# Two 64-column matmuls per key block, replaced by full-width matmuls with zero-padded values, in an attention and two-layer kernel

### What does this kernel compute?

```python
# attention: batch 4, 8 heads, 576 tokens, head size 64
scores = scale * np.matmul(q, k.transpose(0, 1, 3, 2))
thresh = np.max(scores, axis=-1, keepdims=True) - tau
scores = np.where(scores >= thresh, scores, -1000000000.0)
attn = np.exp(scores - np.max(scores, axis=-1, keepdims=True))
attn = attn / (np.sum(attn, axis=-1, keepdims=True) + 1e-09)
attn_out = np.matmul(attn, v)
x = attn_out.transpose(0, 2, 1, 3).reshape(2304, 512)
# layer 1 (512 -> 2048 -> 512), then layer 2
h = x @ w_in;  x = (h - np.tanh(h)) @ w_out
h = x @ w_in2; out = (h * (1.0 / (1.0 + np.exp(-h)))) @ w_out2
```

### What does the change do?

Each product of a key block was two matmuls, one per head: weights of 64 value columns (128x64), written to that head's 64 partitions of `pv`. Now each head's matmul has weights 128 columns wide and writes all 128 partitions. The values lie in device memory and in `v_all` as [head 0, zeros, head 1], 192 columns per key block; the window for head 0 is [head 0, zeros], that for head 1 [zeros, head 1], and both accumulate into the same `pv`. The last 64 keys of both heads, which stand one above the other in `pR` and were multiplied twice with a zero-padded half each, are now one matmul. A half thus has 9 matmuls instead of 10. They are divided over four pipeline steps (2, 2, 2 and 3) instead of two steps with 2 and 3 key blocks, and the last step of a half is the same as before. `v_all` grows from 640 to 896 columns per buffer.

```diff
--- before.py
+++ after.py
@@ -42,8 +42,9 @@
 L_NORM = L_S + 4
 L_T = L_S + 6
 
-VCOLS = (FULL + 1) * P
-L_PV = {L_S + 15: (0, 0, 2), L_S + 17: (0, 2, 5), L_S + 19: (1, 0, 2), L_S + 21: (1, 2, 5)}
+VCOLS = FULL * 3 * DH + P
+L_PV = {L_S + 14: (0, 0, 2), L_S + 15: (0, 2, 4), L_S + 16: (0, 4, 6), L_S + 17: (0, 6, 9),
+        L_S + 18: (1, 0, 2), L_S + 19: (1, 2, 4), L_S + 20: (1, 4, 6), L_S + 21: (1, 6, 9)}
 L_OUT = {L_S + 18: 0, L_S + 22: 1}
 TAIL = (PAIRS - 1) * TILES + max(L_OUT) + 1
 
@@ -210,10 +211,10 @@
         hid = [ctx.enter_context(nc.psum_tensor(f"hid{u}", [P, CHUNK], F32)) for u in range(HBANKS)]
         acc = [ctx.enter_context(nc.psum_tensor(f"acc{u}", [P, CHUNK], F32)) for u in range(KC)]
 
-        def v_of(u, c, h):
-
-            at = c * P + h * DH
-            return v_all[u][:, at:at + DH]
+        def v_main(u, c, h):
+
+            at = c * 3 * DH + h * DH
+            return v_all[u][:, at:at + P]
 
 
         tau_loaded = sem("tau_loaded")
@@ -658,8 +659,8 @@
                             p = q // TILES
                             u, g = p % 2, PAIRS * B + p
                             cols = slice(a * HALF, (a + 1) * HALF)
-                            keys = [[pT[u][:, h, c, cols] for h in range(2)] for c in range(FULL)]
-                            keys += [[pR[u][:, cols], pR[u][:, cols]]]
+                            todo = [(v_main(u, c, h), pT[u][:, h, c, cols]) for c in range(FULL) for h in range(2)]
+                            todo += [(v_all[u][:, FULL * 3 * DH:], pR[u][:, cols])]
 
                             def need(number):
 
@@ -671,15 +672,13 @@
                                     pe.wait_ge(out_taken, 2 * g + a)
 
                                 need(5 if a == 0 else UNITS - 2)
-                            if i1 == FULL + 1:
+                            if i1 == len(todo):
 
                                 need(UNITS - 3 if a == 0 else UNITS - 1 + (p < PAIRS - 1))
-                            for c in range(i0, i1):
-
-                                for h in range(2):
-                                    last = pe.matmul(pv[h * DH:(h + 1) * DH, 0:HALF], v_of(u, c, h), keys[c][h],
-                                                     start=(c == 0), stop=(c == FULL))
-                            if i1 == FULL + 1:
+                            for i in range(i0, i1):
+                                last = pe.matmul(pv[:, 0:HALF], *todo[i],
+                                                 start=(i == 0), stop=(i == len(todo) - 1))
+                            if i1 == len(todo):
                                 last.then_inc(pv_done, 1)
 
                 for k in ks:
@@ -814,12 +813,13 @@
 
 
     vp = by_pair(v).reshape(BATCH * PAIRS, 2, SEQ, DH)
-    v_main = vp[:, :, :FULL * P].reshape(-1, 2, FULL, P, DH).transpose(3, 0, 2, 1, 4)
+    v_main = np.zeros((P, BATCH * PAIRS, FULL, 3, DH), v.dtype)
+    v_main[:, :, :, 0::2] = vp[:, :, :FULL * P].reshape(-1, 2, FULL, P, DH).transpose(3, 0, 2, 1, 4)
     v_rest = np.zeros((2, DH, BATCH * PAIRS, 2, DH), v.dtype)
     for h in range(2):
         v_rest[h, :, :, h] = vp[:, h, FULL * P:].transpose(1, 0, 2)
-    v_in = np.concatenate([v_main.reshape(P, BATCH * PAIRS, FULL * P),
-                           v_rest.reshape(P, BATCH * PAIRS, P)], axis=2)
+    v_in = np.concatenate([v_main.reshape(P, BATCH * PAIRS, FULL * 3 * DH),
+                           v_rest.reshape(P, BATCH * PAIRS, 2 * DH)], axis=2)
 
     w_in = np.stack([
         np.stack([wi.reshape(KC, P, FT, P).transpose(1, 2, 0, 3).reshape(P, FT, CHUNK),
```

### What does the profiler show before the change?

The page is one execution under the profiler, slowest core; times in us unless marked ns, Lnnn a source line. Parts: engine busy times, 40 slices in busy tenths (PEclk is TensorE's granted clock), DMA queues, the critical chain, the costliest instruction groups (busy, mean ns, idle before and its releaser), DMA issues.

```text
span 1113.2 us, 15403 instructions
## 1 busy us (share of the span) xinstructions
PE 1069.0 (96%) x5808; PEld 875.8 (79%) x5808; DVE 565.9 (51%) x1148; ACT 405.7 (36%) x830; POOL 264.1 (24%) x240
## 2 busy tenths in 40 slices
PE   5899999999999999999999999999999999999998
PEld 3666676767668888888888889888888888888898
DVE  7999999999866643343343334522222222222222
ACT  5888888888852221121111111432111111111111
POOL 2676766666444300000000000354000000000000
PEclk9999999999999999999999999999999999999999
DMA  6142424242133300000000000232100010010010
GB/s 151 43 110 57 108 61 104 64 101 67 51 103 107 95 1 0 2 0 0 0 0 0 0 0 1 59 127 80 37 2 1 0 38 0 0 38 0 0 39 19
DMA packets 15193, 46.37 MB, mean 42 GB/s; under 512 B 2080, under 2 KB 2592, under 8 KB 15136
## 3 DMA queue, kind: packets, MB, share of 16 engines
q1 hardware_dynamic: 15136, 45.62, 14.6%
HBM read 40.89 MB, written 4.72 MB: 41 GB/s over the span
## 4 chain that ended last, share of the span: by engine, by line
PE 77%; DVE 17%; issue 5%; ACT 1%; SPq 0%; DMA 0%; POOL 0%; DVEq 0%; ACTq 0%; POOLq 0%
PE hid L758 35%; PE acc L774 35%; DVE probs L549 8%; DVE stats L565 4%; DVE probs L581 3%; PE scores L715 3%; PE pv L680 3%; PE tps L737 1%; DVE x_lo L602 0%; SPq L278 0%; DVE rowsum_e L558 0%; ACT w_parts L448 0%; DVE rinv L574 0%; DMA q_raw<-q_in 0%; ACT pT L405 0%
## 5 line engine op out<-in xcount | busy, mean ns | idle before, releaser
L758 PE MATMUL hid<-x_hi,w_parts 128*128 128x512 f32 (+1 forms) x1280 | 384.9, 368 | 2.9 <-DVE x_lo L602 2.1
L774 PE MATMUL acc<-g_hi,w_parts 128*128 128x512 f32 (+1 forms) x1280 | 384.1, 368 | 0.0
L758 PEld LDWEIGHTS hid<-x_hi,w_parts 128*128 128x128 f32 x1280 | 234.2, 189 | 44.4 <-DVE x_lo L602 2.2
L774 PEld LDWEIGHTS acc<-g_hi,w_parts 128*128 128x128 f32 x1280 | 234.2, 189 | 39.9
L758 PE MATMUL hid<-x_lo,w_parts 128*128 128x512 f32 (+1 forms) x640 | 235.4, 368 | 0.0
L774 PE MATMUL acc<-g_lo,w_parts 128*128 128x512 f32 (+1 forms) x640 | 235.4, 368 | 0.0
L616 DVE CAST g_hi<-h_act 128x512 fp32r<-128x512 f32 (+1 forms) x160 | 70.0, 438 | 271.2 <-ACT h_act L472 268.4
L372 POOL TENSOR_TENSOR w_parts<-w_raw,w_parts 128x1024 fp32r<-128x1024 f32 x30 | 73.2, 2443 | 398.3 <-ACT w_parts L448 398.3
L611 DVE TENSOR_TENSOR h_act<-hid,h_act 128x512 f32<-128x512 f32 (+1 forms) x80 | 51.0, 638 | 200.9 <-ACT h_act L469 200.9
L469 ACT ACTIVATE h_act<-hid 128x512 f32<-128x512 f32 (+1 forms) x80 | 44.4, 555 | 292.6 <-PE hid L758 292.6
L472 ACT ACTIVATE h_act<-hid 128x512 f32<-128x512 f32 (+1 forms) x80 | 44.4, 555 | 291.4 <-PE hid L758 291.3
(11 more groups left out here) (46 smaller groups left out, 747.0 us busy)
## 6 DMA issues: line engine op xcount, KB each, us to landing
w_raw<-w_in SPq DMA_DIRECT2D x32, 512.0 KB, 3.4
k_raw<-k_in SPq DMA_DIRECT2D x30, 288.0 KB, 4.7
q_raw<-q_in SPq DMA_DIRECT2D x30, 288.0 KB, 5.9
v_all<-v_in SPq DMA_DIRECT2D x16, 320.0 KB, 3.2
out<-xT SPq DMA_DIRECT2D x4, 1024.0 KB, 4.2
k_raw<-k_in SPq DMA_DIRECT2D x4, 144.0 KB, 3.0
q_raw<-q_in SPq DMA_DIRECT2D x4, 144.0 KB, 3.0
out<-xT SPq DMA_DIRECT2D x1, 512.0 KB, 2.9
```

The lines of the kernel that those rows point to most:

```text
L758: last = pe.matmul(hid[f % HBANKS][:, 0:w], a, b[:, kc, 0:w], start=(kc == 0 and i == 0), stop=(kc == KC - 1 and i == 2))
L774: last = pe.matmul(acc[n][:, 0:w], a, b[f % GRING][:, 0:w], start=(f == 0 and i == 0), stop=(f == FT - 1 and i == 2))
```

### How fast was the old version?

| | |
|---|---|
| time, median of 3 runs | 1115.19 us (1114.97 to 1115.6) |
| the profiled execution's own time | 1114.97 us |
| its span | 1113.2 us |
| granted TensorE clock | 1.00 of full speed |
| TensorE matmul busy | 1069.0 us (96%) |
| TensorE weight load busy | 875.8 us (79%) |
| VectorE busy | 565.9 us (51%) |
| ScalarE busy | 405.7 us (36%) |
| GpSimd busy | 264.1 us (24%) |
| products with the values (line 680) | first start 40.6 us, last start 320.0 us |

### What was expected?

The prediction took TensorE to bound the attention stage after the change: 64 us of added product time, less 21 us absorbed by waits and 8 us from width changes, gives +35 us, so 1150 us, range 1138 to 1163.

### What happened to the run time?

New time over old: 1.0181, so slower.

The kernel with the change takes 1135.49 us (median, 1135.19 to 1137.23) against 1115.39 us for the kernel before in the same comparison: 1.0181 of its time, 95% interval 1.0164 to 1.02. It is slower by 20.1 us.

The account below looks back on a forecast made before the run.

Parts of the forecast that it names:

- The larger value loads: Value loads of 448 KB instead of 320: said to have whole pairs of time, so no cost was counted.
- Two half-width matmuls run side by side: Attention products: two heads overlap in the array's column halves, 0.249 us a pair; a full-width piece takes all 0.249 us.
- +64 us of product time: TensorE's products in attention: 4.48 us against 2.49 us, +1.99 us in each of 32 halves.
- 8 us given back at the changes of width: Before the products: about 8 of 10.4 us of idle weight-loader time saved, if caused by changing to half-width weights and back.
- the 1.3 us in a pair: TensorE's slack in each head pair of the attention stage: busy 17.04 us of about 18.36 us.
- TensorE's waits absorb 21 us: Attention stage: TensorE's waits for VectorE's masking, 20.6 us, take up nearly that much of the added product time.
- Spreading over eight steps: Each half product divided over four steps instead of two: said to help fill TensorE's waits, with no size given.
- VectorE's 17.20 us: VectorE's busy time in each head pair of about 18.36 us in the attention stage, read as near its limit.
- the occupation: Net added time from TensorE's longer products in the attention stage: 64 - 21 - 8 = +35 us.

### Why the time rose, and why the prediction missed it

**The outcome.** The kernel went from 1115.4 to 1135.5 us. The main cause is that the full-width matmul gives up the overlap of the two heads: full-width matmuls in the old four steps took 31.3 us more than the kernel before, half-width matmuls in the new eight steps 3.6 us less. It acts in two ways. First, TensorE becomes the bound: with the collision named next taken away by one small GpSimd write in each pair, and every full-width matmul kept, the kernel took 1125.9 us, TensorE busy 18.80 us of each pair's 18.80. That is 10.7 us of the 20.1. Second, in tile 2 of a pair (of nine, numbered 0 to 8) VectorE is now released by TensorE's scores: its maximum starts 0.13 us after they end, where it had started 0.57 us after them before the change. So it runs about 0.08 us later against GpSimd; its statistics operation, a small one between the maximum and the masking, then waits for GpSimd's first subtraction of the keys, 1.45 to 1.46 us instead of 0.22 in 12 pairs, and 1.10 us in one more. Starting that subtraction some 0.14 us later took 9.6 us off. The larger value loads play no part: in the waits from 30 to 370 us no engine waits for `v_all`.

**Two half-width matmuls run side by side: right.** The prediction read this from four open matmuls and pieces that start two at a time. After the change a full-width piece took 0.2425 us where a pair of half-width pieces had taken 0.249. The kernel before, with the same half-width matmuls in an order in which neighbours use the same 64 columns, took 1152.9 us, and its pieces started about 0.24 us apart. The Trainium skill, "TensorEngine Tiling (Array Packing)", Key Properties, states that different tiles can load weights and multiply in parallel; the traces agree, with that 0.249 us for two.

**+64 us of product time: nearly right.** In a block of products, pairs of half-width pieces and single full-width pieces both start 0.2425 us apart; the 0.249 us also holds a first step that is 0.05 us longer before (three steps take 1.19 - 0.41 = 0.78 us before and 1.14 - 0.41 = 0.73 after, in the lines below). So 18 steps replace 10, +1.94 us in each of 32 halves, +62 us.

**8 us given back at the changes of width: the term that failed.** With the collision taken away TensorE was busy 18.80 us in a pair, against 17.04 before: +1.76 us, 28 us in 16 pairs. The prediction had 64 - 8 = 56. So some 34 us, not 8, come back. The prediction had read only the idle time of the weight loader. TensorE's timeline shows a block of products before (transposes, products, then scores):
```profile
210.75 0.66 PE L737 MATMUL tps<-ident,probs 128*128 128x128 f32 x4
211.33 1.19 PE L680 MATMUL pv<-pT,v_all 128*64 128x288 f32 x8
212.35 0.65 PE L680 MATMUL pv<-pR,v_all 128*64 128x288 f32 x4
212.94 0.40 PE L715 MATMUL scores<-k_lo,q_parts 128*128 128x288 f32 x1
213.17 0.29 PE L715 MATMUL scores<-k_hi,q_parts 128*128 128x288 f32 x1
```
and after:
```profile
222.35 0.66 PE L736 MATMUL tps<-ident,probs 128*128 128x128 f32 x4
222.84 1.14 PE L679 MATMUL pv<-pT,v_all 128*128 128x288 f32 x4
223.81 0.65 PE L679 MATMUL pv<-pR,v_all 128*128 128x288 f32 x2
224.09 0.51 PE L714 MATMUL scores<-k_lo,q_parts 128*128 128x288 f32 x1
224.44 0.30 PE L714 MATMUL scores<-k_hi,q_parts 128*128 128x288 f32 x1
```
From the first transpose to the second piece of scores it is 2.42 us before (210.75 to 213.17) and 2.09 after (222.35 to 224.44), with the same transposes and scores and six steps of 0.2425 us in both. The difference is 0.33 us a block, an estimate of 21 us in the 64 blocks of before. The half-width matmuls in eight steps have twice as many such blocks and the same matmuls, and there TensorE was busy 17.75 us in a pair, 0.71 more for four blocks more. By the Trainium skill, "TensorEngine Tiling (Array Packing)", Key Properties, changing the tiling mode drains TensorE; these 0.33 us agree with that.

The rest lies in the waits. TensorE's timeline of before around one of them, and four transposes in its chain of waits with the collision taken away, when no wait follows:
```profile
204.15 0.60 PE L737 MATMUL tps<-ident,probs 128*128 128x128 f32 x4
205.04 0.40 PE L715 MATMUL scores<-k_lo,q_parts 128*128 128x288 f32 x1 [0.29 <-DVE probs L581]
205.28 0.29 PE L715 MATMUL scores<-k_hi,q_parts 128*128 128x288 f32 x1
205.41 0.29 PE L715 MATMUL scores<-k_lo,q_parts 128*128 128x288 f32 x1
```
```profile
164.50 0.44 PE tps L739 x4
```
The transposes ahead of a wait are recorded as busy for 0.60 us, where they hold the next work up for 0.44 only, and the first two scores after it start 0.24 us apart instead of 0.13. So each wait puts some 0.27 us into the busy time, beside the idle time that the view of waits counts. From 30 to 350 us TensorE waited 55 times before and 6 times with the collision taken away: 49 x 0.27 = 13 us. The two estimates together, 21 + 13, are the 34 us. Put the other way, TensorE had more slack than the 1.3 us in a pair that the prediction took for it.

**TensorE's waits absorb 21 us: right for occupation alone.** 28 less the 21 us of slack leaves 7 us; the measured 10.7 us also has the first and last pairs, where the slack is smaller or missing (the last half alone went from 2.57 to 4.15 us). In the kernel as changed the waits didn't vanish: 8.6 us of them were left, because the collision made new ones.

**Spreading over eight steps: named, but given no number.** With full-width matmuls in the old four steps the kernel took 1146.4 us, so spreading gives back 10.9 us; with half-width matmuls it gained 3.6 us (1111.5 us). The forecast of 1150 us comes close to the width alone in the old steps, but by a sum that lacked two terms.

**VectorE against GpSimd: not in the prediction at all.** It took VectorE's 17.20 us as given. With nothing changed in the kernel before but a small VectorE write that moved its operations in tile 2 by 0.1 us, the kernel took 1136.2 us: VectorE can lose 20 us with no matmul changed. The signs stood in the trace of before: 14 statistics operations of tile 5 took 0.99 us or more, held by GpSimd's subtraction of the queries, and those of tile 2 ran 0.09 us ahead of its subtraction of the keys. The Trainium skill, "SBUF — State Buffer", SBUF: two separate sides, explains such a wait by a port pair that VectorE and GpSimd share, locked for a whole instruction, and counts a VectorE operation with two SBUF inputs against a GpSimd operation that reads SBUF. The statistics operation has two SBUF inputs, and it ends 0.01 to 0.02 us after the subtraction, which agrees. The kernel before agrees too, with an operation of GpSimd that has one input, its scaling of the probabilities: in tile 3 the scaling ran from 201.54 to 202.28 us, and the statistics that started at 201.90 took 0.40 us and ended with it, to 0.02 us. The page's rule that whichever starts first gets the pair fits wherever the recorded starts lie 0.09 us or more apart in these runs; closer than that the recorded order doesn't tell: the statistics were recorded 0.01 to 0.02 us ahead of the subtraction and waited all the same.

So the direction and the mechanism were right, and the size was too large by 15 us: the occupation was put at 35 and is 11, and a collision of 10 us that the sum didn't have brought the time back towards the forecast.

### What carries over to other kernels?

Count what runs at once before counting instructions: one full-width matmul in place of two half-width ones saves records and no matmul time, if the two had overlapped; what it did save here, an estimated 0.33 us a block, was the change between half and full width. TensorE's busy time held part of its waits here, so its slack was larger than its idle time showed. When a change to one engine shifts another by a tenth of a microsecond, look in the new trace for short operations whose longest duration grew while the median stayed; a collision found that way can be undone by a small delay of the other engine. And divide a long block over the steps of the pipeline whatever its width; here that was worth 3.6 us with half-width matmuls and 10.9 us with full-width ones.

### What did the runs show of the hardware?

- A two-column VectorE operation with two SBUF inputs takes 0.22 us when it starts 0.09 us or more ahead of a 1.42 us GpSimd subtraction, and 1.42 to 1.46 us when the two starts are recorded within 0.02 us of each other.
- GpSimd's one-input scaling of the probabilities (0.75 us) holds the same operation up as well. In the kernel before, the statistics of tile 3 started 0.35 us into a scaling in 14 pairs; they took 0.40 to 0.42 us and ended about 0.01 us after it. VectorE's and GpSimd's timelines of one of them:
```profile
201.90 0.40 DVE L565 SCALAR_TENSOR_TENSOR stats<-stat_scale,finemax,stat_bias 128x2 f32<-128x2 f32 x1
...
201.54 0.74 POOL L344 TENSOR_SCALAR probs<-probs,rinv 128x576 f32<-128x576 f32 x1
```
- In the same 64 columns half-width fp32 pieces of 288 columns start 0.24 us apart; when the next one goes to the other 64 columns the two start within 0.01 us of each other.
- A 96-column VectorE write recorded at 0.14 us moved the statistics by only about 0.01 us against GpSimd; one of 192 columns (0.22 us) was enough for the collision.
